# Locality bits of a head pair by four unsplit fp32 matmuls in two column halves, in place of twelve fp32r matmuls in two groups

### What does this kernel compute?

```python
q, k, v: (2, 8, 768, 64)   proj: (64, 6)
q_bits = (q @ proj) > 0            # 6 bits of each query
k_bits = (k @ proj) > 0            # 6 bits of each key
mask   = bucket(q_bits)[:, None] == bucket(k_bits)[None, :]
scores = where(mask, q @ k.T / 8, -1e9)
attn   = softmax(scores)           # sum + 1e-9 in the divisor
out    = attn @ v
...
# then x = mish-like MLP(out): 1536 x 512 -> 2048 -> 512
# then 8 experts: relu(x @ w1[e]) @ w2[e], weighted by a routed P
```

### Which lines change?

The raw rows of a pair are loaded once more, queries of both heads stacked on 128 partitions (`q_pair`), and keys likewise (`k_pair`). The bits are then four plain fp32 matmuls with a 128x64 weight (`proj_pair`), the keys into PSUM partitions 0 to 63 and the queries into 64 to 127 of one item, behind the transposes of step 7. VectorE reads both halves one after the other behind step 7; the item is released by the second. The third head's own raw buffer, the copies `t_q` and `t_k` and the split projections fall away. For the first pair the raw rows come as `q_pair` and `k_pair` too: ScalarE rounds six half tiles, VectorE makes three low parts, and GpSimd makes the two copies of the queries, one high and one low part. There scores(0) waits, through `items_used`, for both key compares.

```diff
-        return 4 + 14 * pair + s + ((s > 7) + (s > 8) if pair + 1 < PAIRS else 0)
-
-    def bits_item(pair, side):
-        return side if pair == 0 else 4 + 14 * (pair - 1) + (8, 10)[side]
+        return 4 + 13 * pair + s + (s > 7 if pair + 1 < PAIRS else 0)
+
+    def bits_item(pair):
+
+        return 4 + 13 * (pair - 1) + 8 if pair else 1
...
+        def load_pair(pair, signals):
+            for rows, raw, sems in ((q_pair, q_t, signals[0:2]), (k_pair, k_t, signals[2:4])):
+                for j in range(2):
+                    sp.dma_start(rows[D * j:D * j + D, :], raw[2 * pair + j, 0:D, :]).then_inc(sems[j], 16)
+
+        load_pair(0, first_loaded)
+        load_qk(2, [heads_loaded[0]] * 2)
         load_qk(3, [heads_loaded[1]] * 2)
         for h in range(4):
             load_v(h)
...
-        def bits(pair, side):
-
-            item = bits_item(pair, side)
-            if pair == 0:
-                pe.wait_ge(first_lows, 2 + 2 * side)
-            else:
-                pe.wait_ge(head_parts, 4 * (2 * pair + 1) + 4)
-                pe.wait_ge(both_made, 4)
-                if side == 0:
-                    pe.wait_ge(t_q_copied[pair % 2], 32 * ((pair + 1) // 2))
-                else:
-                    pe.wait_ge(t_k_copied, 32 * pair)
+        def bits(pair, item, sides):
+
             if item >= 2:
                 pe.wait_ge(items_used, item - 1)
             for c in range(2):
                 cols = slice(c * HS, (c + 1) * HS)
...
-                for i, (w, x) in enumerate(parts):
-                    last = pe.matmul(score_ps[item % 2][:, c, 0:HS], w, x, start=(i == 0),
-                                     stop=(i == len(parts) - 1))
+                for rows, raw in sides:
+                    last = pe.matmul(score_ps[item % 2][rows, c, 0:HS], proj_pair[:, :], raw[:, cols], start=True, stop=True)
             last.then_inc(items_ready, 1)
+
+        def pair_bits(pair):
+            pe.wait_ge(q_pair_loaded, 32 * pair)
+            pe.wait_ge(k_pair_loaded, 32 * pair)
+            bits(pair, bits_item(pair), ((slice(0, D), k_pair), (slice(D, P), q_pair)))
...
             turn(n)
+            if s == 7 and pair + 1 < PAIRS:
+                pair_bits(pair + 1)
             if w >= 1 and i == 3:
                 reciprocals(w - 1)
-            if s == 7 and pair + 1 < PAIRS:
-                bits(pair + 1, 0)
-            if s == 8 and pair + 1 < PAIRS:
-                bits(pair + 1, 1)
...
             if pair >= 1:
 
-                compare(k_mask[D:P, 2 * pair % 4, :], item, ALU.subtract, 1).then_inc(items_used, 1)
+                dve.wait_ge(q_compared, pair + 1)
+                compare(k_mask[D:P, slot, :], bits_item(pair), half, ALU.subtract, offset).then_inc(items_used, 1)
                 return
-            compare(k_mask[D:P, 0, :], item, ALU.subtract, 1).then_inc(k_masked, 1)
-            compare(k_mask[D:P, 1, :], item, ALU.subtract, 1).then_inc(items_used, 1)
+            compare(k_mask[D:P, 0, :], 1, half, ALU.subtract, offset).then_inc(k_masked, 1)
+
+            dve.wait_ge(q_compared, 1)
+            compare(k_mask[D:P, 1, :], 1, half, ALU.subtract, offset).then_inc(items_used, 2)
...
             if s == 7 and pair + 1 < PAIRS:
                 query_bits(pair + 1)
-            if s == 8 and pair + 1 < PAIRS:
                 key_bits(pair + 1)
```

More of the change, by code:

```diff
@@ L73, in attention @@
     k_raw = nc.alloc_sbuf_tensor_at("k_raw", [P, 2, S], F32, offset=shared.w_hi_at + 8 * S)
[L76 to L81, removed]
+    q_pair = nc.alloc_sbuf_tensor_at("q_pair", [P, S], F32, offset=shared.w_lo_at)
+    k_pair = nc.alloc_sbuf_tensor_at("k_pair", [P, S], F32, offset=shared.w_lo_at + 4 * S)
     w_raw = nc.alloc_sbuf_tensor_at("w_raw", [P, 4, 2 * NC], F32, offset=shared.w_lo_at)
@@ L92, in attention @@
     q_bits = sb("q_bits", [P, S], BF16)
-    p_raw = sb("p_raw", [P, 2, P])
-    pq_hi = sb("pq_hi", [P, 2, P], F32R)
-    pk_st = sb("pk_st", [P, 2, P], F32R)
+    proj_pair = sb("proj_pair", [P, D])
+    key_consts = sb("key_consts", [P, 6])
+    g_rest = sb("g_rest", [P, 10 * D])
     assert nc.sbuf_base - shared.prob_at >= 32 * NC
@@ L100, in attention @@
     v_sb = sb("v_sb", [P, 4, QT, D])
-    pq_lo = sb("pq_lo", [P, 2, P], F32R)
-    pk_top = sb("pk_top", [P, 2, P], F32R)
     eps_col = sb("eps_col", [P, 1])
@@ L117, in attention @@
     first_loaded = [sem(f"first_loaded{i}") for i in range(4)]
-    proj_ready = sem("proj_ready")
-    proj_highs = sem("proj_highs")
-    cleared = sem("cleared")
+    ident_ready = sem("ident_ready")
+    proj_loaded = sem("proj_loaded")
+    key_consts_loaded = sem("key_consts_loaded")
+    q_pair_loaded = sem("q_pair_loaded")
+    k_pair_loaded = sem("k_pair_loaded")
     eps_set = sem("eps_set")
@@ L125, in attention @@
     first_lows = sem("first_lows")
+    first_copies = sem("first_copies")
+    q_compared = sem("q_compared")
     items_ready = sem("items_ready")
@@ L129, in attention @@
     k_masked = sem("k_masked")
-    t_q_copied = [sem("t_q_copied0"), sem("t_q_copied1")]
-    t_k_copied = sem("t_k_copied")
-    both_made = sem("both_made")
     k_copied = sem("k_copied")
@@ L159, in score_item, with parts @@
         pair, s = divmod(n - 2, PS)
-        return 4 + 14 * pair + s + ((s > 7) + (s > 8) if pair + 1 < PAIRS else 0)
-    def bits_item(pair, side):
-        return side if pair == 0 else 4 + 14 * (pair - 1) + (8, 10)[side]
+        return 4 + 13 * pair + s + (s > 7 if pair + 1 < PAIRS else 0)
+    def bits_item(pair):
+        return 4 + 13 * (pair - 1) + 8 if pair else 1
+    def parts(h, n):
+        return 4 * (h - 2) + n
     def pair_scored(pair):
@@ L190, in sync @@
             load_v(h)
+        sp.wait_ge(first_copies, 4)
+        sp.wait_ge(first_highs, 6)
+        sp.wait_ge(first_lows, 3)
+        sp.wait_ge(items_ready, bits_item(0) + 1)
+        load_pair(1, [q_pair_loaded] * 2 + [k_pair_loaded] * 2)
         for h in range(2, BH):
-            sp.wait_ge(head_parts, 4 * h + 1)
+            sp.wait_ge(head_parts, parts(h, 1))
             sp.dma_start(as_f32(q_mask[0:D, h % 4, :]), as_f32(q_st[0:D, h % 4, :])).then_inc(q_copied[h % 4], 16)
[L196 to L203, removed]
+            sp.wait_ge(head_parts, parts(h, 4))
             if h + 2 < BH:
@@ L211, in sync @@
             if h % 2 == 1:
-                sp.wait_ge(items_used, bits_item(h // 2, 1) + 1)
+                sp.wait_ge(items_used, bits_item(h // 2) + 1)
                 sp.dma_start(as_f32(k_mask[D:P, h % 4, :]), as_f32(k_mask[D:P, h % 4 - 1, :])).then_inc(k_copied, 16)
-        sp.wait_ge(head_parts, 4 * BH)
-        sp.wait_ge(items_ready, bits_item(PAIRS - 1, 1) + 1)
+                if h // 2 + 1 < PAIRS:
+                    load_pair(h // 2 + 1, [q_pair_loaded] * 2 + [k_pair_loaded] * 2)
+        sp.wait_ge(items_ready, bits_item(PAIRS - 1) + 1)
         for u in range(4):
@@ L224, in gpsimd @@
     def gpsimd(pool):
-        pool.memset(one[:, :], 1.0).then_inc(proj_ready, 1)
-        pool.memset(ident[:, :], 0.0).then_inc(proj_ready, 1)
-        pool.wait_ge(proj_ready, 2)
+        pool.memset(one[:, :], 1.0).then_inc(ident_ready, 1)
+        pool.memset(ident[:, :], 0.0).then_inc(ident_ready, 1)
+        pool.wait_ge(ident_ready, 2)
         pool.affine_select(out=ident[:, :], in_=ident[:, :], compare_op=ALU.not_equal, fill=1.0,
[L229 to L236, removed]
+                           base=0, pattern=[[-1, P]], channel_multiplier=1).then_inc(ident_ready, 1)
+        for j in range(2):
+            pool.wait_ge(first_loaded[j], 16)
+            if j:
+                pool.wait_ge(first_copies, 1)
+            else:
+                pool.wait_ge(ident_ready, 3)
+            half = slice(D * j, D * j + D)
+            round_high(pool, q_mask[0:D, j, :], q_pair[half, :], one[half, :]).then_inc(first_copies, 1)
+        pool.wait_ge(first_loaded[2], 16)
+        pool.wait_ge(first_copies, 2)
+        round_high(pool, k_hi[D:P, 0, :], k_pair[0:D, :], one[0:D, :]).then_inc(first_copies, 1)
+        pool.wait_ge(first_highs, 5)
+        pool.wait_ge(first_copies, 3)
+        pool.tensor_tensor(k_mask[0:D, 1, :], k_pair[D:P, :], as_f32(k_hi[D:P, 1, :]), ALU.subtract)\
+            .then_inc(first_copies, 1)
+        pool.wait_ge(first_copies, 4)
         def split(h):
@@ L244, in split @@
             q_low, k_low = q_st[D:P, slot, :], k_mask[0:D, slot, :]
-            q_rows, k_rows = (third_raw[:, 0, :], third_raw[:, 1, :]) if h == 2 else (q_raw[:, raw, :], k_raw[:, raw, :])
+            q_rows, k_rows = q_raw[:, raw, :], k_raw[:, raw, :]
             round_high(pool, q_st[:, slot, :], q_rows, one[:, :]).then_inc(head_parts, 1)
-            pool.wait_ge(head_parts, 4 * h + 1)
+            pool.wait_ge(head_parts, parts(h, 1))
             pool.tensor_tensor(q_low, q_rows[D:P, :], as_f32(q_low), ALU.subtract).then_inc(head_parts, 1)
-            pool.wait_ge(head_parts, 4 * h + 2)
+            pool.wait_ge(head_parts, parts(h, 2))
```

(99 more changed lines are left out.)

### Where does the old version spend its time?

How to read it: one execution, slowest core, us unless ns; L and a number is a source line. 1 busy time by engine, 2 the same in 40 slices (tenths; PEclk the granted TensorE clock), 3 DMA queues, 4 the chain that set the end, 5 groups by cost and what they waited for, 6 DMA issues and landing times.

```text
span 1506.1 us, 19807 instructions
## 1 busy us (share of the span) xinstructions
PE 1498.1 (99%) x7721; PEld 1295.2 (86%) x7721; DVE 705.0 (47%) x1248; ACT 557.4 (37%) x1034; POOL 562.0 (37%) x420
## 2 busy tenths in 40 slices
PE   8999999999999999999999999999999999999999
PEld 7777777888888888999889988999889998899888
DVE  7767763111122466654444544444444444444444
ACT  7777776444453522234123232231222312223221
POOL 5644654444443533315133152331522415324040
PEclk9999999999999999999999999999999999999999
DMA  5443323333221201011010110110101101011011
GB/s 177 128 136 94 108 88 126 99 98 96 94 93 40 73 1 57 7 50 56 1 56 14 43 57 0 57 31 26 56 1 56 43 14 57 1 57 52 5 39 60
DMA packets 38173, 88.32 MB, mean 59 GB/s; under 512 B 4736, under 2 KB 6912, under 8 KB 38080
## 3 DMA queue, kind: packets, MB, share of 16 engines
q1 hardware_dynamic: 37792, 86.92, 18.5%
q10 hardware_dynamic: 288, 0.13, 0.0%
HBM read 74.26 MB, written 3.15 MB: 51 GB/s over the span
## 4 chain that ended last, share of the span: by engine, by line
PE 99%; DVE 1%; DMA 0%; ACT 0%; issue 0%; SPq 0%; ACTq 0%
PE ps L1069 12%; PE ps L1070 12%; PE ps L1068 12%; PE wide_ps L1000 10%; PE wide_ps L1002 10%; PE wide_ps L1001 10%; PE ps L354 5%; PE ps L369 5%; PE wide_ps L654 3%; PE ps L707 3%; PE wide_ps L655 3%; PE ps L708 3%; PE wide_ps L656 3%; PE ps L709 3%; PE wide_ps L310 2%; PE wide_ps L311 2%
## 5 line engine op out<-in xcount | busy, mean ns | idle before, releaser
L1070 PE MATMUL ps<-w_lo,ge_hi 128*128 128x512 f32 x768 | 300.2, 391 | 0.0
L1069 PE MATMUL ps<-w_hi,ge_lo 128*128 128x512 f32 x768 | 299.9, 391 | 0.0
L1068 PE MATMUL ps<-w_hi,ge_hi 128*128 128x512 f32 x768 | 299.4, 390 | 0.0
L947 POOL TENSOR_TENSOR w_lo<-stage_a,w_hi 128x512 fp32r<-128x512 f32 x64 | 63.7, 1016 | 513.6 <-ACT w_hi L1163 513.6
L1343 DVE SCALAR_TENSOR_TENSOR out_sb<-ps,route,out_sb 128x512 f32<-128x512 f32 x168 | 126.1, 751 | 228.4 <-PE ps L1070 228.4
L1199 ACT ACTIVATE ge_hi<-c 128x384 fp32r<-128x384 f32 x192 | 96.9, 525 | 296.3 <-DVE c L1305 167.2
L1070 PEld LDWEIGHTS ps<-w_lo,ge_hi 128*128 128x128 f32 x768 | 144.1, 188 | 30.3
L1069 PEld LDWEIGHTS ps<-w_hi,ge_lo 128*128 128x128 f32 x768 | 144.2, 188 | 28.6
L1068 PEld LDWEIGHTS ps<-w_hi,ge_hi 128*128 128x128 f32 x768 | 144.3, 188 | 28.4
L1000 PE MATMUL wide_ps<-xa_hi,w_hi 128*128 128x384 f32 x448 | 150.5, 336 | 0.1
L1002 PE MATMUL wide_ps<-xa_hi,w_lo 128*128 128x384 f32 x448 | 150.1, 335 | 0.0
(11 more groups left out here) (176 smaller groups left out, 2967.2 us busy)
## 6 DMA issues: line engine op xcount, KB each, us to landing
staged<-slices SPq DMA_DIRECT2D x44, 512.0 KB, 3.6
stage_a<-slices SPq DMA_DIRECT2D x32, 512.0 KB, 5.1
stage_b<-slices SPq DMA_DIRECT2D x64, 256.0 KB, 2.8
k_raw<-k_t SPq DMA_DIRECT2D x15, 384.0 KB, 4.2
q_raw<-q_t SPq DMA_DIRECT2D x13, 384.0 KB, 3.4
v_sb<-v_p SPq DMA_DIRECT2D x16, 192.0 KB, 2.5
out<-out_sb SPq DMA_DIRECT2D x12, 256.0 KB, 2.0
q_mask<-q_st SPq DMA_DIRECT2D x14, 192.0 KB, 4.3
```

Of the source, the lines that this page charges most:

```text
L1068: pe.matmul(bank, ge_hi[:, f, rows], w2_hi[:, f, :], start=(f == 0), stop=False)
L1069: pe.matmul(bank, ge_lo[:, f, rows], w2_hi[:, f, :], start=False, stop=False)
L1070: last = pe.matmul(bank, ge_hi[:, f, rows], w2_lo[:, f, :], start=False, stop=(f == 3))
```

### How long did it take before?

| | before |
|---|---|
| time, median of 3 | 1507.06 us (1507.05 to 1507.48) |
| the profiled execution's own time | 1507.94 us |
| its span | 1506.1 us |
| PE busy | 1498.1 us (99%) |
| DVE, ACT, POOL busy | 705.0, 557.4, 562.0 us (47%, 37%, 37%) |
| chain that ended last | PE 99%, DVE 1% |
| granted TensorE clock | 0.999 of full over the span, 0.94 in the first 30 us |
| `clamp`, DVE L442, 128x768 | 951 ns each, x96 |
| exponential, ACT L546, 128x768 | 933 ns each, x96 |

### What happened to the run time?

Change in run time: +0.64%.

The changed kernel took 1516.9 us (median of 4 runs, 1516.82 to 1518.67) against 1507.27 us of the kernel before (1507.05 to 1508.13). The ratio is 1.0064, 95% interval 1.0052 to 1.0077: slower by 0.64%, or 9.6 us. The profiled execution took 1518.67 us, with a span of 1516.6 us, 10.5 us more than the span before. The other three executions of the changed kernel had spans of 1514.8 to 1514.9 us, so the profile shows some 1.8 us that they did not have.

What follows compares the result with a forecast made beforehand. The prediction took TensorE, busy 99% of the span, to bound attention. A loss of 3.5 us in the pairs less 2 us gained at the start made +1.5 us, so 1508.5 us, range 1504.8 to 1511.6.

Steps and rivals of the forecast that it cites:

- TensorE's work falls by 0.8 us a pair: Steps 7 to 10 of seven pairs: twelve fp32r matmuls (2.28 us) give way to four fp32 calls (at most 1.51 us).
- The scores that need the bits' buffer, those made in step 9, wait for both compares and start as before, so the gain is gone: Attention, step 9: scores wait for two back-to-back compares of 1.02 us each and start near 90.2, as before (90.12).
- The later query mask costs 0 to 0.9 us a pair, likeliest 0.5: Attention: query mask ends near 94.1 instead of 92.7, delaying ScalarE's move and step 10's transposes; +3.5 us in all.
- the sum: Whole kernel: +3.5 us in the pairs and -2 us at the start, giving +1.5 us.
- the 3.5 forecast: Attention, seven pairs: the later query mask and transposes of step 10 were to cost +3.5 us in all.
- The start gains 2 us: Kernel start: shorter loads and bits needing no low parts put the key compares (12.65 to 14.61) about 2 us earlier.
- the pairs' term: Attention, steps 7 to 10 of seven pairs: likeliest 0.5 us a pair lost, or +3.5 us.

### Why was the prediction wrong?

It said 1508.5 us, no change, with 1504.8 to 1511.6 as the range. The kernel took 1516.9 us against 1507.27.

**The cause.** By the two traces the loss of 10.5 us has three parts: 5.1 us in attention, 4.0 us in the experts' stage, 1.4 us at the start. By the medians it is 9.6 us, which leaves some 0.5 us for the start. The prediction foresaw the mechanism of the first part and had its size too small; it had nothing for the second, and for the third a gain that did not come. The first and largest comes from the release of a buffer: the bits of queries and keys now fill one PSUM item, which VectorE frees only after two compares in a row, so that TensorE's next scores into it wait, and everything behind the compares on VectorE and ScalarE comes later. TensorE had no wait in attention from 30 to 240 us before; in the changed kernel it waits seven times for the second compare (4.8 us) and seven times for ScalarE's move of a transposed half (1.3 us), and attention grows from 210.88 to 215.97 us though the bits themselves cost 0.8 us a pair less. With the second compare cut from 1.01 to 0.61 us in six pairs, attention took 2.4 us less, 0.40 a pair; with one of the two query masks moved behind that move, 2.7 us less, 0.39 a pair. The second part has nothing to do with bits: with 224 bytes of padding, which put the experts' buffers back to their address, and no other edit, the kernel took 1513.21 us instead of 1516.9, and the kernel before with these buffers moved by 32 bytes took 1510.9 instead of 1507.64.

**"TensorE's work falls by 0.8 us a pair": right.** Four fp32 calls in two column halves held TensorE for 1.45 us where twelve fp32r matmuls had held it for 2.26. The halves do run at the same time: four calls on both took 1.45 us, and at the start two calls on one half took 1.44 (6.09 to 7.53). The Trainium skill, "TensorEngine Tiling (Array Packing)", section "Overview", gives up to two times for a dimension of at most 64, and the trace agrees with its 1.45 against 1.44 us.

**"The scores that need the bits' buffer, those made in step 9, wait for both compares and start as before, so the gain is gone": right.** They started 3.76 us behind the first bits, where it had been 3.70, at the end of the second compare and after 0.68 us without work.

**"The later query mask costs 0 to 0.9 us a pair, likeliest 0.5": right in mechanism and near in size.** The stretch from step 9's scores to step 10's transposes grew by 0.48 us, 0.35 of them at ScalarE's late move. The sum per pair was still short. TensorE also took 0.80 us and not 0.64 from the transposes of step 7 to the first bits, for which the sum had no term. Nothing is shown waiting there; whether the half width or the fp32 matmuls cost it, no run separates. Together it was 0.73 us a pair, 5.1 us in all, against the 3.5 forecast.

**"The start gains 2 us": wrong, it gained nothing, and lost 1.4 us in the profiled runs.** The step took it that shorter loads and bits without low parts bring the key compares earlier. The bits were ready early, but VectorE was not free to read them: the low parts of the queries took 2.27 and 2.11 us beside GpSimd's copies, where they had taken 0.95 and 1.15, so the query compare began at 10.01 us and the key compares at 12.49, against 12.65. With the copies given back to ScalarE these two took 0.95 and 0.96 us. In another profiled kernel with the changed start, the first took 0.95 us with GpSimd at work and GpSimd's two copies took 3.84 us instead of 3.07; there the first scores came at 12.92 us and not 14.58. The Trainium skill, "GPSIMD Engine Reference", section "Specifications", says that GpSimd shares its SBUF interfaces with VectorE and contends with instructions that have two SBUF inputs; the subtracts have two, and these numbers agree. The compares, which read PSUM, took 1.02 us in both kernels. The first scores also had to wait for both key compares, and TensorE was idle for 3.82 us ahead of them; between 12 and 20 us its granted clock was 0.79 of full, thus partly at 1.2 GHz and not 2.4, where it had been 1.00. From the first scores to the first values it took 12.96 or 12.97 us in the three profiled kernels whose clock was 1.00 in that stretch, and 13.6 to 14.7 us in the five where it was 0.57 to 0.79.

The start also varies. In three other profiled kernels with the changed start the first values came between 26.8 and 29.2 us. An estimate for the executions without a profile, their spans less the profiled stages behind the start: 26.5 to 26.7 us in the other three of the changed kernel, 25.9 to 29.1 us in those of the kernels tried with that start, and 25.8 to 27.5 us in those of the kernel before. So in a good execution the new start is as fast as the old one and in a bad one it is slower; it is never the 2 us faster that the sum counted on. Moving the copies did not make the kernel faster (1517.78 us).

**What the sum left out: the stages behind attention.** The prediction let them move along unchanged. The first dense stage did (265.79 us against 265.78). The experts took 4.0 us more. The diff shows the reason only in its allocations: three buffers of 3072 bytes together became 2848, and the experts' buffers, placed behind them, moved down by 224 bytes. Without this the kernel took 1513.2 us, still above the 1508.5 us forecast by 4.7 us and outside the range: the pairs' term was 1.6 us too low, and the 2 us at the start did not come; the rest is the variation of the start.

**What stays open.** Why 32 bytes off a multiple of 64 cost 4 to 5 ns of a matmul that reads the moved buffers and 64 bytes next to none, even 1.1 us less over the stage; what the 0.16 us ahead of the bits are; and when in the start the granted clock falls. TensorE had been idle for 2.3 to 3.8 us ahead of the first scores in the five kernels where it fell behind them, and for 0.8 us in the three where it did not.

### What carries over to other kernels?

When work is taken off the busiest engine, follow the buffer it fills to the instruction that releases it: two reads in a row of one item gave back here all that the matmuls had saved, and they delayed every later instruction of two other engines. Read a diff's allocations as part of the change: a buffer that shrinks moves all that is placed behind it, and a tuned stage far away can pay for that; padding it back is one edit and was worth 3.7 us of 9.6. Before believing a difference of a few microseconds, look at what the start did in each execution: here the same instructions took 26.8 to 29.2 us to the first values. An engine put to work beside another that was idle can slow it, so take a duration only from a stretch where the same neighbours are busy.

### What did the runs show of the hardware?

- The place of a matmul's moving operand matters a little. The 384-column fp32r matmuls that stream `xa_hi` took 339 ns in the five profiled kernels whose buffers lay 32 bytes past a multiple of 64 in SBUF, and 335 to 336 ns in the three at a multiple. Over the experts' stage, with its other shifted buffers, that is 4 us, 0.26% of the whole. The Trainium skill, "SBUF — State Buffer", section "Operand start alignment", only asks for a multiple of the element size and says that this is about legality, not speed.
- VectorE's 64x768 subtract of two SBUF operands took 0.95 us alone. Beside GpSimd it took 2.1 to 2.3 us in most profiled kernels; in one it took 0.95 us and two copies on GpSimd took 3.84 us instead of 3.07. The compare from PSUM took 1.02 us in both cases.
- TensorE's granted clock between 12 and 20 us was 0.57 to 0.79 of full in the five kernels that had left it idle for 2.3 to 3.8 us ahead of the first scores, and 1.00 in the three with 0.8 us; the five all had the changed start, the three the start of before. Where it was low, the score matmuls took 0.52 us instead of 0.33.
- The compare of 384 columns took 0.61 us and that of 768 took 1.01, so by an estimate from these two about 0.2 us of each is fixed (2 x 0.61 - 1.01).
